# Scaling the queries a pair ahead, one mask product for two tiles, and inputs laid out by partition

### What is the reference?

```python
def reference(q, k, v, ...):            # q, k, v: 4 batches, 8 heads, 576 tokens, 64 wide
    s = np.matmul(q, k.transpose(0, 1, 3, 2)) / 8
    s = np.where(pos[:, None] // 64 >= pos[None, :] // 64, s, -1e9)   # blocks of 64, causal
    a = exp(s - max(s)); a /= sum(a) + 1e-9
    x = np.matmul(a, v)                 # -> 2304 tokens x 512
    x = moe(x, w_gate, w1, w2, capacity)          # 8 experts, 512 -> 1024 -> 512, relu, best expert
    return moe2(x, w_skip, w_gate2, w1b, w2b)     # the same with a skip test, residual added
```

### What does the change do?

There are three parts. `QUICK` goes from 2 to 3, so pair 2 is scaled by ScalarE and split by VectorE as pairs 0 and 1 are, and GpSimd scales pair p + 1 before it splits pair p. In step 0 tile 0 computes 128 columns and no longer 256, the bank is started once for both tiles, and one mask product per head serves both. The weights and values arrive rearranged on the host, so that what one partition gets is one contiguous stretch; the values are padded to 640 rows there, so that GpSimd no longer clears the tails.

```diff
-    QUICK, RAWS = 2, 3
+    QUICK, RAWS = 3, 3
-        mask_k = sb("mask_k", [P, BLK], bf16)
+        mask_k = sb("mask_k", [P, 2, BLK], bf16)
 def load_w(eng, phase, e, slot, nth):
-            eng.dma_start(w1s[slot][:, :, :], a[e, :, :].rearrange("(c p) f -> p c f", p=P)
+            eng.dma_start(w1s[slot][:, :, :], a[e, :, :].rearrange("p (c f) -> p c f", f=F)
...
 def load_v(pair):
-                for h in range(2):
-                    sp.dma_start(vn[par][:, h, 0:NI - 1, :],
-                                 v[b, 2 * u + h, 0:(NI - 1) * P, :].rearrange("(c p) d -> p c d", p=P)
-                                 ).then_inc(v_loaded[par], 16)
-                    sp.dma_start(vn[par][0:LAST, h, NI - 1, :], v[b, 2 * u + h, (NI - 1) * P:S, :]
-                                 ).then_inc(v_loaded[par], 16)
+                sp.dma_start(vn[par][:, :, :, :], v[b, u, :, :].rearrange("p (h c d) -> p h c d", h=2, c=NI)
+                             ).then_inc(v_loaded[par], 16)
...
 # GpSimd
-                link(g.memset(vn[par][BLK:P, :, NI - 1, :], 0.0))
...
                 if pair < QUICK:
                     copy_qlast(pair)
+                    if pair == QUICK - 1:
+                        scale_q(QUICK)
                 else:
-                    scale_q(pair)
+                    if pair + 1 < PAIRS:
+                        scale_q(pair + 1)
                     for part in range(4):
                         split_qk(pair, part)
...
 # ScalarE, round_qk
-                if pair >= QUICK and part == 0:
+                if pair >= 2 and part == 0:
                     act.wait_ge(scores_ready, STEPS * (pair - 1))
...
 # TensorE, step_scores
                     for tile in STEP_TILES[n]:
-
-                        c = max(EXT[tile], 2 * P)
+                        c = EXT[tile]
                         for i, (q_, k_) in enumerate(split):
                             for h in range(2):
                                 own = slice(h * DH, (h + 1) * DH)
                                 mm(scores[g % 2][:, h, BEGIN[tile]:BEGIN[tile] + c], q_[own, tile * P:(tile + 1) * P].bitcast(f32r),
-                                   k_[own, 0:c].bitcast(f32r), start=(i == 0), stop=False)
-                        end = BEGIN[tile] + EXT[tile]
-                        for h in range(2):
-                            own = slice(h * DH, (h + 1) * DH)
-                            last = mm(scores[g % 2][:, h, end - BLK:end], mask_q[own, :], mask_k[own, :], start=False, stop=True)
+                                   k_[own, 0:c].bitcast(f32r), start=(i == 0 and tile == STEP_TILES[n][0]), stop=False)
+
+
+                    tiles = len(STEP_TILES[n])
+                    end = BEGIN[tile] + EXT[tile]
+                    for h in range(2):
+                        own = slice(h * DH, (h + 1) * DH)
+                        if tiles == 2:
+                            masked = scores[g % 2][:, h, :].rearrange("p (t n) -> p t n", t=2)[:, :, BLK:2 * BLK]
+                        else:
+                            masked = scores[g % 2][:, h, end - BLK:end].unsqueeze(1)
+                        last = mm(masked, mask_q[own, :], mask_k[own, 0:tiles, :], start=False, stop=True)
```

More of the change, by code:

```diff
@@ L22, in attention_moe_moe_kernel @@
     B, H, DH, S = q.shape
-    E, D, F = w1.shape
+    D, E = w_gate.shape
+    F = w1.shape[2] // (D // 128)
     N = B * S
@@ L300, in load_w @@
             a, c = ((w1, w2), (w1b, w2b))[phase]
-            eng.dma_start(w1s[slot][:, :, :], a[e, :, :].rearrange("(c p) f -> p c f", p=P)
+            eng.dma_start(w1s[slot][:, :, :], a[e, :, :].rearrange("p (c f) -> p c f", f=F)
                           ).then_inc(w1_loaded[slot], 16)
-            eng.dma_start(w2s[slot][:, :, :], c[e, :, :].rearrange("(c p) d -> p c d", p=P)
+            eng.dma_start(w2s[slot][:, :, :], c[e, :, :].rearrange("p (c d) -> p c d", d=D)
                           ).then_inc(w2_loaded[slot], 16)
@@ L323, in load_v @@
                 b, u, par = pair // NPAIR, pair % NPAIR, pair % 2
-                for h in range(2):
-                    sp.dma_start(vn[par][:, h, 0:NI - 1, :],
-                                 v[b, 2 * u + h, 0:(NI - 1) * P, :].rearrange("(c p) d -> p c d", p=P)
-                                 ).then_inc(v_loaded[par], 16)
-                    sp.dma_start(vn[par][0:LAST, h, NI - 1, :], v[b, 2 * u + h, (NI - 1) * P:S, :]
-                                 ).then_inc(v_loaded[par], 16)
+                sp.dma_start(vn[par][:, :, :, :], v[b, u, :, :].rearrange("p (h c d) -> p h c d", h=2, c=NI)
+                             ).then_inc(v_loaded[par], 16)
             def load_quarter_w1(e, u):
-                sp.dma_start(w1s[e][:, u, :], w1[e, u * P:(u + 1) * P, :]).then_inc(w1_loaded[e], 16)
+                sp.dma_start(w1s[e][:, u, :], w1[e, :, u * F:(u + 1) * F]).then_inc(w1_loaded[e], 16)
             def load_quarter_w2(e, u):
                 sp.dma_start(w2s[e][:, 2 * u:2 * u + 2, :],
-                             w2[e, 2 * u * P:(2 * u + 2) * P, :].rearrange("(c p) d -> p c d", p=P)
+                             w2[e, :, 2 * u * D:(2 * u + 2) * D].rearrange("p (c d) -> p c d", d=D)
                              ).then_inc(w2_loaded[e], 16)
@@ L468, in _ @@
             link(g.memset(mask_q[:, :], 0.0))
-            link(g.memset(mask_k[:, :], 0.0))
+            link(g.memset(mask_k[:, :, :], 0.0))
             for half in (0, DH):
                 link(g.memset(mask_q[half:half + 1, 0:BLK], 1.0))
-                link(g.memset(mask_k[half:half + 1, :], MASKED))
+                link(g.memset(mask_k[half:half + 1, :, :], MASKED))
             pool.sem_inc(masks_made, 1)
@@ L1448, in step_pv @@
                 if n == 0:
-                    pe.wait_ge(v_loaded[par], 64 * (pair // 2 + 1))
+                    pe.wait_ge(v_loaded[par], 16 * (pair // 2 + 1))
                 pe.wait_ge(probsT_copied[0], g + 1)
@@ L1671, with _by_partition, _pairs_by_partition @@
 _INS = ['q', 'k', 'v', 'moe_w_gate', 'moe_w1', 'moe_w2', 'moe_capacity', 'moe2_w_skip', 'moe2_w_gate', 'moe2_w1', 'moe2_w2']
+def _by_partition(a):
+    n, rows, cols = a.shape
+    return a.reshape(n, rows // 128, 128, cols).transpose(0, 2, 1, 3).reshape(n, 128, rows // 128 * cols)
+def _pairs_by_partition(np, a):
+    batch, heads, seq, dim = a.shape
+    whole = np.zeros((batch, heads, -(-seq // 128) * 128, dim), a.dtype)
+    whole[:, :, :seq, :] = a
+    whole = whole.reshape(batch, heads // 2, 2, -1, 128, dim)
+    return whole.transpose(0, 1, 4, 2, 3, 5).reshape(batch, heads // 2, 128, -1)
 def kernel(**inputs):
@@ L1687 @@
             a = _np.ascontiguousarray(a.transpose(0, 1, 3, 2))
+        if name[-2:] in ("w1", "w2"):
+            a = _np.ascontiguousarray(_by_partition(a))
+        if name == "v":
+            a = _np.ascontiguousarray(_pairs_by_partition(_np, a))
         arrays[f"in_{name}"] = a
```

### What does the profiler show before the change?

How to read it: one execution, slowest core, us unless ns; L and a number is a source line. 1 busy time by engine, 2 the same in 40 slices (tenths; PEclk the granted TensorE clock), 3 DMA queues, 4 the chain that set the end, 5 groups by cost and what they waited for, 6 DMA issues and landing times.

```text
span 677.7 us, 16585 instructions
## 1 busy us (share of the span) xinstructions
PE 650.0 (96%) x5392; PEld 568.2 (84%) x5393; DVE 369.9 (55%) x1029; ACT 268.6 (40%) x657; POOL 220.0 (32%) x343
## 2 busy tenths in 40 slices
PE   7699998998999999999999999999999999999997
PEld 5588777776878889898899888888899999899996
DVE  3577885896898733367633366434721463411144
ACT  4466756665765122244422244113222352311233
POOL 5744536536542214222232112222122131112112
PEclk9899997998999999999999999999999999999999
DMA  8555654634532358410710148882364788701101
GB/s 215 153 152 192 202 191 125 237 106 133 176 90 91 102 115 317 178 32 25 264 55 31 47 167 310 315 315 78 125 243 159 272 291 299 271 31 49 44 18 34
DMA packets 62621, 105.87 MB, mean 156 GB/s; under 512 B 26413, under 2 KB 26925, under 8 KB 62576
## 3 DMA queue, kind: packets, MB, share of 16 engines
q1 hardware_dynamic: 52512, 81.03, 36.1%
q0 software_dynamic: 8912, 22.36, 10.0%
q10 hardware_dynamic: 1152, 1.87, 0.9%
HBM read 83.44 MB, written 28.63 MB: 165 GB/s over the span
## 4 chain that ended last, share of the span: by engine, by line
PE 85%; DVE 6%; POOL 3%; issue 3%; DMA 2%; ACT 1%; DVEq 0%; POOLq 0%; ACTq 0%; SPq 0%
PE ps L1562 33%; PE ps L1570 26%; PE ps L1467 6%; PE ps L1418 5%; PE ps L1442 5%; PE ps L1474 3%; PE ps L1534 2%; DVE negmax L828 2%; PE ps L1408 2%; DMA queue<-xs,idxq 2%; PE ps L1435 1%; PE ps L1540 1%; PE ps L1548 1%; DMA rows<-queue 0%; DVE probsT L847 0%
## 5 line engine op out<-in xcount | busy, mean ns | idle before, releaser
L1562 PE MATMUL ps<-xT,w 128*128 128x128 f32 x1344 | 159.4, 276 | 1.2 <-issue 1.0
L1562 PEld LDWEIGHTS ps<-xT,w 128*128 128x128 f32 x1344 | 155.1, 192 | 5.0 <-issue 3.0
L1570 PE MATMUL ps<-w_hi,hT_hi 128*128 128x512 f32 x256 | 104.6, 409 | 0.5 <-DVE hT_lo L1097 0.3
L1570 PE MATMUL ps<-w_lo,hT_hi 128*128 128x512 f32 x256 | 100.2, 391 | 0.0
L1570 PE MATMUL ps<-w_hi,hT_lo 128*128 128x512 f32 x256 | 99.8, 390 | 0.0
L1243 ACT ACTIVATE probs<-ps,negmax 128x128 f32<-128x128 f32 (+3 forms) x128 | 66.1, 525 | 52.6 <-DVE negmax L828 52.6
L1562 PE MATMUL ps<-xT,w_last 128*128 128x128 f32 x704 | 86.3, 277 | 0.4 <-issue 0.4
L1562 PEld LDWEIGHTS ps<-xT,w_last 128*128 128x128 f32 x704 | 82.3, 192 | 3.4 <-issue 2.6
L1309 ACT ACTIVATE hT_hi<-ps 128x512 fp32r<-128x512 f32 x64 | 38.0, 593 | 117.2 <-PE ps L1562 117.2
L1097 DVE SCALAR_TENSOR_TENSOR hT_lo<-ps,hT_hi 128x512 fp32r<-128x512 f32 x64 | 44.2, 691 | 63.2 <-ACT hT_hi L1309 60.4
L548 POOL DMA_INDIRECT out<-xs,idxo x32 | 37.4, 1169 | 109.9 <-DVE xs L1130 102.4
(11 more groups left out here) (191 smaller groups left out, 958.9 us busy)
## 6 DMA issues: line engine op xcount, KB each, us to landing
w2all<-in_moe_w SPq DMA_DIRECT2D x10, 2048.0 KB, 14.9
w<-in_moe_w SPq DMA_DIRECT2D x7, 2048.0 KB, 9.6
rows<-queue POOLq DMA_DIRECT2D x36, 257.0 KB, 3.0
w2all<-in_moe_w SPq DMA_DIRECT2D x16, 512.0 KB, 6.1
w<-in_moe_w SPq DMA_DIRECT2D x12, 512.0 KB, 4.8
w_last<-in_moe_w SPq DMA_DIRECT2D x3, 2048.0 KB, 9.4
out<-pad SPq DMA_DIRECT2D x4, 1152.0 KB, 7.1
qn<-in_q SPq DMA_DIRECT2D x15, 288.0 KB, 6.2
```

What stands on the lines that cost most here:

```text
L1562: last = mm(hTp[j // 4][:, j % 4, :], w1s[slot][:, c, j * P:(j + 1) * P], xT[:, c, :], start=(c == 0), stop=(c == DC - 1))
L1570: last = mm(yp, h_[:, j, :].bitcast(f32r), w_[:, j, :].bitcast(f32r), start=(j + n == 0), stop=(j == FC - 1 and n == 2))
```

### How long did it take before?

| what | value |
|---|---|
| median of 3 runs | 678.43 us (677.98 to 680.78) |
| the profiled execution's own time | 679.43 us |
| its span, first to last instruction | 677.7 us |
| mean granted TensorE clock | 0.987 of full |
| busy: TensorE, its weight loads | 650.0, 568.2 us |
| busy: VectorE, ScalarE, GpSimd | 369.9, 268.6, 220.0 us |
| DMA packets, bytes | 62621, 105.87 MB; 26413 packets under 512 B |
| chain that ended last: TensorE, VectorE, GpSimd | 85%, 6%, 3% |
| TensorE's longest waits up to 250 us | ScalarE 4.4 us (near 29 us), issue 3.3 us (near 101 us), issue 3.0 us (near 157 us) |

### What was predicted before the run?

TensorE was taken to bound the kernel almost everywhere. The terms gave 678.4 - 5 - 0.7 - 1 + 2 = 673.7 us, or 676.1 with the dearer narrow pass; the forecast was 675.0 us, 8 in 10 within 669.5 and 680.

### Faster or slower?

The kernel after takes 663.12 us (median of 4 runs, 662.77 to 664.99) against 679.43 us of the kernel before in the same comparison (4 runs, 677.98 to 680.78).

A forecast was written before the change was run, and what follows sets the result against it.

The forecast's parts named there:

- two waits marked "issue": Attention stage: stalls of instruction issue of 3.3 and 3.0 us, given no term in the sum.
- a third one: Strongest way to a slower end: another issue stall with slow clock, beside dear narrow passes and small start gain: 684 us.
- The wait at the start: Start of pair 2: ScalarE's 5.96 us wait for GpSimd's scaling goes, with its slow clock: 5 us saved, net.
- The deduction of about 1 us for VectorE's extra operations: Start of pair 2: VectorE's four extra operations take about 1 us off the gain there.
- The narrow passes: Tile 0, 128 columns in three passes: 2.5 us saved or, likelier two to one, 4.4 us lost; mean 2 lost.
- The masks: TensorE's own work: one mask start of 0.04 to 0.1 us fewer per pair, 1 us in 16 pairs.
- The layouts: Loads: packets get longer, but TensorE hardly waits for a load, so nothing was counted.
- the shorter list: Before the first scores: GpSimd no longer clears the value tails, 0.7 us saved.

### Why was the prediction wrong?

The forecast was 675.0 us with a range of 669.5 to 680; measured were 663.12 us. The direction was right, the size was not.

**What made the kernel 16 us faster.** It was GpSimd's order of work. GpSimd scaled the queries of a pair only when it came to that pair, behind whatever stood before: at pair 2 behind its constants and padding stores, at pairs 8 and 12 behind a scatter that waits about 4 us for indices. ScalarE's rounding waited for the scaling, the copies that TensorE needs waited behind the rounding in ScalarE's order, and TensorE stood still three times, for 4.4, 3.3 and 3.0 us, each time followed by work at the lower clock (granted clock 0.50). With pair 2 taken off GpSimd and every later scaling issued a pair ahead, and nothing else changed, the kernel took 662.34 us, 16.2 us less than before. With all the rest of the change and the old order of scaling it took 675.48 us, 3.1 us less.

**The step that failed: two waits marked "issue" were taken for a cost of instruction issue, and scaling a pair ahead got no term in the sum.** The forecast knew the stalls of 3.3 and 3.0 us near 101 and 157 us; it named them only as something that could grow by a third one. They were the same wait as the one at the start. The profile names no releaser for TensorE there; ScalarE's timeline in the same microseconds names it ("3.72 <-POOL qn"), with GpSimd's scatter right ahead of the scaling ("4.12 <-DVE idxq"). With only these two scalings moved ahead of the scatter, in a kernel otherwise as before, the time fell by 8.0 us to 670.59 us (0.9860 to 0.9893 of before). In the full change these stretches, pairs 6, 7, 10 and 11, save 9.3 us. This one term, put at nothing, is most of the 11.9 us between forecast and result.

**The wait at the start: right, and a little small.** The forecast gave 5 us for pair 2's wait with its slow clock. Taking pair 2 off GpSimd alone made the kernel 7.2 us faster (671.40 us). Of this, 5.9 us had been gained by the last transposition of pair 1; 1.6 us more came in pairs 6 and 7, where this kernel's trace has no lower clock behind the second stall. The wait of 4.35 us went and the granted clock stayed at 1.00 where it had been 0.50. The deduction of about 1 us for VectorE's extra operations fits too: TensorE now waits 0.85 us for a copy of VectorE, where its longest wait for such a copy was 0.3 us. VectorE made it behind a low part of pair 2, for which it had itself waited 0.98 us for ScalarE. The first row is of that kernel, the second of the kernel after:

```profile
29.25 0.73 PE L1474 MATMUL ps<-wgx,rows 128*128 128x144 f32 x4 [0.85 <-DVE rows L853]
28.04 0.73 PE L1479 MATMUL ps<-wgx,rows 128*128 128x144 f32 x4 [0.86 <-DVE rows L852]
```

**The narrow passes: a cost forecast that is not there.** Tile 0 computes 128 columns instead of 256 in three passes. The forecast weighed a saving of 2.5 us against a loss of 4.4 us and charged 2 us. Neither came in that size: after the first pass, one over 128 columns and one over 256 both take 0.12 us. Only the first pass of tile 0 is 0.06 us shorter (0.16 against 0.22). The weight loads of these passes follow each other every 0.11 us, narrow or wide; each row below holds the loads of both heads, and the first two rows are of narrow passes, the others of wide ones:

```profile
91.35 0.19 PEld L1416 LDWEIGHTS ps<-kT_hi,qT_lo 64*128 64x128 f32 x2
91.46 0.19 PEld L1416 LDWEIGHTS ps<-kT_lo,qT_hi 64*128 64x128 f32 x2
91.57 0.19 PEld L1416 LDWEIGHTS ps<-kT_hi,qT_hi 64*128 64x128 f32 x2
91.68 0.19 PEld L1416 LDWEIGHTS ps<-kT_hi,qT_lo 64*128 64x128 f32 x2
```

That the weight load is what sets the pace of both is the reading that fits; no kernel varied the weights to show it. The Trainium skill, "TensorE: Matmul & The Clock Gate", section "LDWEIGHTS", counts a load at its columns divided by 1.2, in ns, whatever the number of rows; 128 columns would be an estimated 107 ns. The spacing of 0.11 us agrees with one load, although two are made in it.

**The masks: right in kind, not told from nothing.** One mask product fewer per pair was forecast to save 1 us. One mask product with the narrow tile, and nothing else changed, measured 1.4 us less, which the interval (0.9971 to 1.0002 of before) does not set apart from nothing. In the trace it saves 0.11 us in each of pairs 2 to 4. Of this 0.06 us are the first pass of the narrow tile; the mask product that is gone and the pass that followed it give 0.04 us. No kernel separated the two. It saves nothing in pair 5, which takes 12.63 us with it and 12.62 without: there TensorE's wait for VectorE grew from 0.39 to 0.50 us. The first 0.56 us of the gain lie before the last transposition of pair 0, where the passes ran 0.12 us apart and not 0.21. Tile 1's columns begin at 128, so a tile 0 of 256 columns wrote over half of them. The Trainium skill, "PSUM — Partial Sum Buffer", section "The four PSUM rules", says that a starting matmul clears the written marks over the whole 2 KiB bank, on the partitions that it writes, and that a product overwrites where the mark is clear and adds where it is set; by that, a tile 0 of 256 columns would leave marks under tile 1, which would add to what is there, so the bank can be started once only if tile 0 is narrow. No run here shows that rule.

**The layouts and the shorter list: 0.7 us forecast, about 1 us measured.** The layouts themselves were counted as nothing, the value tails that GpSimd no longer clears as 0.7 us. Half of the packets went (62621 to 30621), and both parts together took 1.25 us off by the medians (0.9960 to 1.0000). They were not separated. The first scores begin 0.37 us earlier with them; the rest of the 1.42 us gained by the last transposition of pair 0 is passes that were 0.12 us apart and not 0.21.

**What the parts did not add up to.** The query part alone gives 16.2 us and the rest alone 3.1 us, but the whole gives 16.3 us; the whole was measured in another comparison than the two parts, and each figure has an interval of 1 to 2 us to either side. The traces show one piece of the missing 3 us: with everything in place TensorE is earlier and then waits for GpSimd's low parts of the keys, 0.46 us at 103.56 and 1.08 us at 153.00 us, where it waited 0.4 us in all with the query part alone. Pairs 7 and 11 took 12.31 and 12.93 us, against 11.98 and 12.31. The attention stage still ended 1.06 us earlier (202.59 against 203.65 us), but what comes behind it was 459.2 us long against 457.4 in these two executions. TensorE's waits there sum to 4.3 us against 3.3; the largest difference is for VectorE's `hT_lo`, 1.2 us against 0.3. Why stays open, and so does the rest; the kernel with masks and layouts but without the query part had 457.8 us there, so the layouts as such are not shown to be the cause.

### What carries over to other kernels?

When an engine that works off its list in order feeds another, look for every place where a short, ready operation stands behind one that waits for something far away, and issue it before that. A wait that the profile calls "issue" is not explained until the timelines of all engines in those microseconds have been read: here the name of the true releaser stood one engine further. The name that the profile does give can be wrong as well: the scatter of the kernel after is put down to ScalarE, and waits for indices of VectorE. And the worth of such a fix can be measured by moving just the one or two operations: two of them were worth 8 us here.

### What did the runs show of the hardware that was not expected?

The same hole costs differently. Near 100 us the kernel before and the one with QUICK = 3 alone both stood for about 3.3 us (3.28 and 3.26). In the kernel before the granted clock then fell to 0.50, the lower of the two levels (1.2 GHz); in the other it stayed at 1.00. The four transpositions right behind the hole took 1.09 us in the one and 0.63 in the other. Pairs 6 and 7 together took 29.98 us in the one and 28.35 in the other, against 24.03 us without the hole (with every scaling a pair ahead). The other kernel's 4.3 us are no more than TensorE's standing: 3.26 us, and 1.18 us at 111.12 us, where the scaling of pair 9 is late. The kernel before has no such second wait, so of its 5.95 us some 2.7 us lie beyond its hole of 3.28 us, in work at the lower clock. Why the clock fell in one and not in the other stays open; behind the hole of 3.02 us near 150 us it fell in the other kernel too. The windows of the two kernels:

```profile
100.00:104.00 4.00, 0.72 (x13) 0.51 (x11) 2.47 (x7) 1.57 (x4) 3.19 (x4) 0.93 0.90 318
104.00:108.00 4.00, 4.00 (x21) 3.31 (x21) 1.72 (x4) 2.29 (x11) 2.90 (x3) 0.50 0.22 80
```

```profile
96.00:98.00 2.00, 0.00 (x0) 0.00 (x0) 0.51 (x3) 1.39 (x4) 1.36 (x2) 1.00 0.97 365
98.00:100.00 2.00, 1.84 (x15) 1.73 (x17) 1.57 (x3) 2.00 (x11) 1.82 (x2) 1.00 0.02 8
```

In the first microseconds the record of the granted clock does not fit the rows. The kernel before shows 1.00 from 6 to 16 us, yet its passes over 256 columns near 7 and 8 us are 0.21 to 0.22 us apart, and 0.12 us in the kernel with the layouts alone, in the same place. The timelines of TensorE, before and then with the layouts alone:

```profile
7.02 0.45 PE L1418 MATMUL ps<-kT_hi,qT_lo 64*128 64x256 f32 x2
7.24 0.45 PE L1418 MATMUL ps<-kT_lo,qT_hi 64*128 64x256 f32 x2
```

```profile
6.50 0.31 PE L1414 MATMUL ps<-kT_hi,qT_lo 64*128 64x256 f32 x2
6.61 0.31 PE L1414 MATMUL ps<-kT_lo,qT_hi 64*128 64x256 f32 x2
```

The Trainium skill, "TensorE: Matmul & The Clock Gate", section "Seeing it yourself", warns that the clock events of a trace have been seen to be unreliable. These rows agree. So the dip that the kernel after records early on and the kernel before does not (0.50 from 10 to 14 us) was very likely there before as well: in both kernels the passes over 384 columns near 10 us are 0.32 us apart, and 0.18 us near 23.6 us in the kernel before.
